# Decay masks of an attention stage: each 128x128 mask read in four pieces out of four SBUF partitions instead of whole out of one

## What was changed

`load_mask` issues four DMAs for each head instead of one. Piece a fills rows 32a to 32a+31 of the mask, reads from partition 16a of the head's 64 (they hold the same numbers), and starts 32a elements further on. Both consumers wait for 8 instead of 2 completions for each pair. The order of the issues and the bytes moved are as before.

```diff
         def mask_ready(eng, pair):
 
             if pair:
-                eng.wait_ge(s_msk[pair], 32)
+                eng.wait_ge(s_msk[pair], 8 * 16)
             else:
                 eng.wait_ge(s_dbl, 3 * 7 - 1)
 ...
             def load_mask(h):
-                row = powers[(h % 2) * DH:(h % 2) * DH + 1, h // 2, 0:P]
-                sp.dma_start(mask[:, h, :], bass.AP(row.tensor, row.offset, [row.ap[0], [1, P], [1, P]]))\
-                    .then_inc(s_msk[h // 2], 16)
+                for a in range(4):
+                    source = (h % 2) * DH + 16 * a
+                    row = powers[source:source + 1, h // 2, 0:P]
+                    sp.dma_start(mask[32 * a:32 * a + 32, h, :],
+                                 bass.AP(row.tensor, row.offset + 32 * a, [row.ap[0], [1, 32], [1, P]]))\
+                        .then_inc(s_msk[h // 2], 16)
```

## The computation

```python
def _attn_ref(q, k, v, lam):                     # q, k, v: (2, 8, 768, 64); lam: (8,)
    block, nb = 64, 768 // 64
    pos = np.arange(block)
    rel = pos[:, None] - pos[None, :]
    Dmask = np.where(rel >= 0, lam[:, None, None] ** rel[None, :, :], 0.0)
    lam_pow = lam[:, None, None] ** (pos[None, :, None] + 1)
    ...
    for b in range(nb):
        intra = np.einsum('bhic,bhjc->bhij', qb, kb) * Dmask[None]
        intra = np.einsum('bhij,bhjd->bhid', intra, vb)
        inter = np.einsum('bhid,bhde->bhie', qb * lam_pow[None], kv_state)
        out[:, :, sl] = intra + inter
        rev_pow = lam[:, None, None] ** (block - 1 - pos[None, :, None])
        kv_state = lam_block[None, :, None, None] * kv_state + np.einsum('bhsd,bhse->bhde', kb * rev_pow[None], vb)
    return out

x = _attn_ref(q, k, v, lam)       # reshaped to (1536, 512)
x = _moe_ref(x, ...)              # top-1 gate, relu(x @ w1[e]) @ w2[e]
return _moe2_ref(x, w_in, w_out)  # h * clip(h + 3, 0, 6) / 6 @ w_out
```

## Where the time went without the edit

| | before |
|---|---|
| median of 3 runs | 468.55 us (468.25 to 468.83) |
| profiled execution, its own time | 468.88 us |
| its span in the trace | 467.1 us |
| TensorE (PE) busy | 458.4 us, 98% |
| ScalarE busy (ACT) | 228.6 us, 49% |
| VectorE busy (DVE) | 294.8 us, 63% |
| mean granted TensorE clock | 0.997 of full speed |
| chain that ended last | PE 95%, DMA 2%, POOL 1%, DVE 1% |
| mask fetches | 6, 64 KB each, landing 4.6 us after the issue in the median |
| attention | about the first 60 us of the span |

### One profiled run, no edit

How to read it: one execution, slowest core, us unless ns; L and a number is a source line. 1 busy time by engine, 2 the same in 40 slices (tenths; PEclk the granted TensorE clock), 3 DMA queues, 4 the chain that set the end, 5 groups by cost and what they waited for, 6 DMA issues and landing times.

```text
span 467.1 us, 8303 instructions
## 1 busy us (share of the span) xinstructions
PE 458.4 (98%) x3032; PEld 419.0 (90%) x3033; DVE 294.8 (63%) x532; ACT 228.6 (49%) x420; POOL 124.6 (27%) x139
## 2 busy tenths in 40 slices
PE   8999999999999999999999999999999999999994
PEld 4878879999999999999999899988998899889983
DVE  7469787757756665347956785698555754575231
ACT  7555464434444334337753555367545563555221
POOL 4553620060006930200323302340264112200004
PEclk9999999999999999999999999999999999999998
DMA  7999799261095324332050122022224220000003
GB/s 248 311 338 294 250 300 340 92 195 31 1 321 177 133 91 161 109 97 83 8 173 23 69 91 91 27 65 91 90 71 156 90 91 0 1 1 2 0 2 135
DMA packets 39864, 56.60 MB, mean 121 GB/s; under 512 B 2577, under 2 KB 26002, under 8 KB 39826
## 3 DMA queue, kind: packets, MB, share of 16 engines
q1 hardware_dynamic: 31362, 46.27, 29.5%
q0 software_dynamic: 1920, 6.29, 3.9%
q10 hardware_dynamic: 6544, 3.54, 2.5%
HBM read 49.41 MB, written 6.29 MB: 119 GB/s over the span
## 4 chain that ended last, share of the span: by engine, by line
PE 95%; DMA 2%; POOL 1%; DVE 1%; issue 0%; ACT 0%; POOLq 0%; DVEq 0%
PE ps L1540 9%; PE ps L1539 9%; PE ps L1541 9%; PE ps L1504 7%; PE ps L1503 7%; PE ps L1502 7%; PE ps L1396 6%; PE ps L1398 6%; PE ps L1397 6%; PE ps L1425 5%; PE ps L1427 5%; PE ps L1426 5%; PE ps L1262 2%; PE ps L1293 2%; PE ps L1289 1%; DMA rows<-x_scratch,ids 1%
## 5 line engine op out<-in xcount | busy, mean ns | idle before, releaser
L1540 PE MATMUL ps<-w_lo,h_hi 128*128 128x512 f32 x192 | 74.9, 390 | 0.0
L1539 PE MATMUL ps<-w_hi,h_hi 128*128 128x512 f32 x192 | 74.8, 390 | 0.0
L1541 PE MATMUL ps<-w_hi,h_lo 128*128 128x512 f32 x192 | 74.7, 389 | 0.0
L1157 DVE TENSOR_TENSOR stage<-ps,stage 128x384 f32<-128x384 f32 x42 | 23.4, 557 | 74.1 <-PE ps L1504 73.6
L1036 DVE TENSOR_TENSOR w_lo<-w_raw,w_hi 128x1024 fp32r<-128x1024 f32 x35 | 48.4, 1421 | 29.7 <-ACT w_hi L628 29.7
L725 ACT ACTIVATE stage<-ps 128x384 f32<-128x384 f32 x42 | 20.6, 492 | 87.9 <-PE ps L1504 87.9
L518 POOL TENSOR_TENSOR sums<-w_raw 128x256 f32<-128x256 f32 x14 | 13.2, 944 | 180.7 <-DVE x_lo L1120 153.2
L1396 PE MATMUL ps<-x_hi,w_hi 128*128 (+2 forms) x160 | 55.6, 348 | 0.0
L1398 PE MATMUL ps<-x_hi,w_lo 128*128 (+2 forms) x160 | 54.7, 342 | 0.0
L1397 PE MATMUL ps<-x_lo,w_hi 128*128 (+2 forms) x160 | 54.5, 341 | 0.0
L628 ACT ACTIVATE w_hi<-w_raw 128x1024 fp32r<-128x1024 f32 x35 | 35.3, 1052 | 23.9 <-PE ps L1427 20.5
(11 more groups left out here) (196 smaller groups left out, 999.8 us busy)
## 6 DMA issues: line engine op xcount, KB each, us to landing
w_raw<-in_moe_w SPq DMA_DIRECT2D x32, 512.0 KB, 6.5
w_raw<-in_moe_w_in SPq DMA_DIRECT2D x16, 512.0 KB, 3.3
w_raw<-in_moe_w_out SPq DMA_DIRECT2D x16, 512.0 KB, 4.9
qk_in<-in_qk SPq DMA_DIRECT2D x16, 384.0 KB, 5.2
kv_in<-in_kv SPq DMA_DIRECT2D x15, 384.0 KB, 4.8
x_scratch<-stage ACTq DMA_DIRECT2D x16, 192.0 KB, 4.9
kv_in<-in_kv ACTq DMA_DIRECT2D x1, 384.0 KB, 3.0
mask<-powers SPq DMA_DIRECT2D x6, 64.0 KB, 4.6
```

The source lines that it names most:

```text
L1539: pe.matmul(o, gh, wh, start=(i == 0 and f == 0), stop=False)
L1540: pe.matmul(o, gh, wl, start=False, stop=False)
L1541: ins = pe.matmul(o, gl, wh, start=False, stop=(i == NPG - 1 and f == 1))
```

## Timing with the edit

Run time went up by 1.5%.

| | before | changed |
|---|---|---|
| median | 468.80 us (468.25 to 470.19, 6 runs) | 475.85 us (474.15 to 478.18, 6 runs) |
| ratio of the times | 1 | 1.0146 (95% interval 1.0126 to 1.0166) |
| profiled execution, its time and its span | 468.88, 467.1 us | 475.79, 474.0 us |
| TensorE busy | 458.4 us | 461.1 us |
| mask issues on SyncE | 6, together 4.15 us | 24, together 15.1 us |

The changed kernel is slower by 7 us, and nearly all of it has arisen before the experts start: the first expert matmul on sorted rows starts at 66.4 us in the trace of before and at 73.1 us in that of the changed kernel, 6.7 us apart, and the ends of the two spans are 6.9 us apart.

A forecast was written before the change was run, and what follows sets the result against it. The prediction took TensorE to bound the kernel, in the attention stage too. It summed 468.55 - 0 for faster fetches + 0.15 to 468.7 us, with a range of 468.0 to 470.2 us.

The forecast's parts named there:

- That TensorE sets the end and that a faster fetch gives nothing back: Attention stage: TensorE busy 4.20 of 4.20 us in 10.8:15, waiting on DVE's st, not masks; faster fetches give about 0.
- The transfer: First mask fetches: 150 GB/s, read as 256 reads out of two partitions; eight source partitions should shorten it.
- The price of an issue: SyncE's mask issues: 24 pieces at 0.38 instead of 6 at 0.60 us, about 5.5 us more, 1.8 per head pair.
- The room in the full queue: SyncE's queue: a qk_in issue of 2.03 us looks like a full queue, giving 1.6 us that earlier issues can take up.
- Where TensorE would feel it: ScalarE's kd of step 2, 0.48 us left, then kd of step 4, waiting for kv_in until 18.20; at most a few tenths.
- The strongest rival: Pieces cost whole-mask issue time; kv_in 2 to 3 us later, TensorE stands some 2, 470.5 us; slower by over 0.2%: 0.29.

## Afterwards

### Why the prediction was wrong

The forecast was 468.7 us, no change that matters, and the kernel went from 468.80 to 475.85 us, out of the range.

**The main cause.** The 18 DMAs more that SyncE issues. Each costs it 0.59 us whatever it moves: a mask copy of 128, 64 or 32 rows, or one row of 64 bytes. With the masks left whole and 18 issues of 64 bytes put behind them, the kernel took 479.08 us against the 469.67 us of the kernel before on the same chip, more than the 477.46 us of the changed kernel there. The loads of qk_in and kv_in, the inputs of each step of the attention, stand behind those issues in SyncE's queue from step 3 on. So the kv_in of step 4 was issued at 18.98 instead of 12.03 us. ScalarE makes kd of it, which TensorE needs, and TensorE stood 3.44 us for kd in steps 2 to 4; 1.67 us more went to a clock that fell after the longest wait. Of the remaining 1.9 us of the 7, 0.9 us arose between step 5 and the experts, and none of it was followed.

**That TensorE sets the end and that a faster fetch gives nothing back**: borne out by the trace of the kernel before, where TensorE was busy 5.00 of 5.00 us in 15:20, but no run tests it, as none had the masks of heads 2 and 3 earlier. The transfer did get shorter, as forecast: the median from issue to landing was 2.7 us for a piece and 4.6 for a whole mask, and ScalarE started kd of step 2 1.66 us after the last mask issue had ended (12.67 - 11.01) instead of 4.31 (11.45 - 7.14). But that issue ended 3.87 us later, so the masks were ready 1.2 us later. How many partitions the pieces are read from did not change the time (477.48 us out of one for each head, 477.46 out of four).

**The price of an issue**: this is the step that failed. All 24 pieces were priced at 0.38 us, the shortest issue of a qk_in load, taken as what any DMA costs while the queue has room. The row of the kernel before gave 0.60 us in the median for a mask and 0.48 at the least, and nothing in it spoke for a lower price at fewer rows. Measured were 0.59 us: 15.1 us of mask issues instead of 4.15, so 11 us more, or 3.8 us in each of the first two stretches, where the prediction had 5.5 and 1.8 us.

**The room in the full queue**: there, but set against too little. A qk_in issue of 2.03 us shrank to 0.43, which gave the 1.6 us that were counted on. But it stands behind the issues of heads 2 and 3, so it could not help their masks, and ahead of the kv_in of step 4 stand two stretches of issues, 7.7 us more together, where the prediction set the 1.6 us against the lateness of one. And such room exists only while much is queued: with a piece of 16 KB every 0.63 us the DMA engines ran at 26 GB/s, and they were busy 0.53 of 15:20 us, where they had been busy 0.96. Lateness adds up over the stretches; it must be summed up to the load that is waited for.

**Where TensorE would feel it**: right. The prediction named kd of step 2, with 0.48 us to spare, and kd of step 4, which waits for kv_in. They came 1.22 and 4.46 us later, and TensorE waited 0.61 and 2.46 us for them. That this would cost nothing or a few tenths came of the wrong price and of the lateness of one stretch taken for that of two.

**The strongest rival**, pieces that cost as much to issue as whole masks so that kv_in lands late, was the true mechanism, but its price was put at 2 us and 470.5 us. It lacked the same sum (kd of step 4 started at 22.66 instead of 18.20 us, 4.46 us later, where 2 to 3 us were allowed for kv_in) and all that the clock costs. The rows that show the clock: four matmuls on `qsT` and `st` took 0.70 us behind the wait of 2.46 us and 0.39 in the same step before the change, with a granted clock of 0.60 in the 4.3 us behind the wait, which lies between the levels of 1.2 and 2.4 GHz as an average of both. With TensorE kept busy through that wait the clock stayed at 1.00 and the way to the next scores took 2.75 us instead of 4.81 in the changed kernel on the same chip; 1.36 us were lost again in a wait for kv_in two steps on, and the kernel's time of 475.86 us, with one run of 479.22, does not show a gain over 477.46.

**How much would have been harmless**: two pieces for each mask, 6 issues more, cost 470.63 against 469.77 us (ratio 1.0013, 1.0002 to 1.0024), a ninth of the loss for a third of the issues. Most of their lateness seems to stay within the slack: the one wait of TensorE behind them was of 1.08 us.

The Trainium skill, "DMA: Bandwidth & Descriptors", section "Rules for kernel authors", says of two transfers to disjoint partition halves "Don't bother" and advises one transfer over 128 partitions, since both share the same engines. The runs agree with the advice: two halves bought nothing (ratio 1.0013), and four quarters cost 1.5%. What four quarters cost here is the time to issue them; no run here tests whether the engines that they share matter.

### What to carry to other kernels

Before a DMA is cut into pieces, read what its issue costs the engine that issues it, take that price for each piece, and sum it up to every load behind it in the same queue: here four pieces for each of six masks held a 384 KB load back by 7 us. Making a fetch faster gains nothing while TensorE does not wait for it, and the issues that do so can cost a lot if they delay another load that has under 0.5 us of slack. Whether the pieces would be harmless when another engine issues them was not tried. And when TensorE is made to stand for some microseconds, add what its clock loses behind the wait.

### What the runs showed of the hardware

- The time that SyncE takes to issue these copies out of `powers` does not go with their size: 0.60 us for 64 KB (128 rows), 0.596 for 64 rows, 0.591 for 16 KB (32 rows), 0.592 for 64 bytes (one row), medians all. Loads of qk_in and kv_in, 384 KB each, take 0.33 to 0.43 us where the queue has room. One load from HBM, `wg` (64 KB), takes 0.59 to 0.61 us as well in the traces of before and changed. What sets the two prices was not tried.
- An issue of 64 bytes can take as long as one of a large load where much is queued: of the 18, the longest took 2.03 us.
- A single source partition does hold up a fetch: the masks were there 2.87 us after the last of eight issues with one source partition for each head and 1.67 us with four, in one trace each. No run shows what more than four would give.
